# Routed experts in chunks of 416 tokens with the weights stationary

### What is the reference?

```python
def _moe_ref(x, w_gate, w_noise, noise, w1, w2):        # x: 1536 x 512, w1: 8 x 512 x 1024, w2: 8 x 1024 x 512
    logits = x @ w_gate
    noise_scale = np.log1p(np.exp(x @ w_noise))
    noisy_logits = logits + noise_scale * noise
    top2 = np.argpartition(-noisy_logits, 2, axis=1)[:, :2]
    ...
    for e in range(E):
        for k in range(2):
            mask = top2[:, k] == e
            h = np.maximum(x[mask] @ w1[e], 0.0)
            out[mask] += top2_w[mask, k, None] * (h @ w2[e])

def _moe2_ref(x, phi, w1, w2):
    logits = x @ phi
    # d: softmax of logits over the tokens, c: softmax over the slots
    slot_input = (d.T @ x).reshape(E, S_per_e, D)
    for e in range(E):
        slot_out[e] = np.maximum(slot_input[e] @ w1[e], 0.0) @ w2[e]
    return c @ slot_out.reshape(n_slots, D)
```

### Which lines change?

Each expert's tokens are laid out in chunks of 416, as four tiles of 104 rows. A chunk's four tiles are gathered into `rows`, transposed side by side into 416 columns, and now the weights are the stationary operand and the 416 tokens stream. The first layer's output then stands with the hidden units on the partitions, so the hidden rows are no longer transposed; ReLU and the split read it from PSUM directly. The second layer's output is copied to `y_t` and transposed back by tile before it is weighted, except for the last expert, whose second layer goes by tile with the tokens stationary. An expert with more than 416 tokens takes a second chunk. Gather and scatter have separate row buffers and separate index tiles, of four columns each. The raw weights share their place with their low part. The rows of x are stored to HBM during attention and no longer in routing; the first expert's quarters are loaded in the order 2, 3 (late in attention), 0, 1 (in routing). The routing's lists have 60 columns over all experts in place of 12 for each of eight. Four of the soft mixture's first matrices are loaded after the last but one expert's products are done.

The diff is cut to its core; removed lines of the experts' stage are left out where the listing above shows them.

```diff
@@ -47,10 +47,17 @@
         self.SLOTS = phi.shape[1]
         self.E2 = moe2_w1.shape[0]
         self.SPE = self.SLOTS // self.E2
+        self.TILES = 4
+        self.TILE = 104
+        self.CHUNK = self.TILES * self.TILE
+        self.CHUNKS = (2 * self.TOK + self.E * self.CHUNK) // self.CHUNK
+        self.COLS = self.CHUNKS * self.TILES
+        self.STEPS = -(-self.TOK // self.CHUNK) - 1
 
 
 
...
@@ -237,6 +244,12 @@
                 for h in range(2):
                     sp.dma_start(v_raw[unit % 2][:, h, :, :], vv[unit, :, h]).then_inc(v_loaded[unit % 2], 16)
 
+            def store_x(unit):
+                sp.wait_ge(x_done, 2 * unit + 2)
+                b, c = unit // (s.UNITS // s.B), unit % (s.UNITS // s.B)
+                rows = dram["x"][b * s.S:(b + 1) * s.S, c * P:(c + 1) * P].rearrange("(p t) n -> p t n", t=T)
+                sp.dma_start(rows, x_all[:, 1 + unit, :, :]).then_inc(shared.x_stored, 16)
+
             for unit in range(2):
                 load_raw(unit)
                 load_v(unit)
@@ -245,13 +258,15 @@
                 load_raw(unit)
                 sp.wait_ge(pv_done, 2 * (unit - 2) + 2)
                 load_v(unit)
-            for j in range(2):
-                shared.load_quarter(sp, w1, w2, 0, j)
+                store_x(unit - 2)
+            for q in (2, 3):
+                shared.load_quarter(sp, w1, w2, 0, q)
+            for unit in range(s.UNITS - 2, s.UNITS):
+                store_x(unit)
 
         @block.gpsimd
         def _(pool):
             make_constants(nc, pool, k, s, const_done)
-            pool.sem_inc(shared.cut_lo_sem, 2)
             g = nc.gpsimd
 
             def cut(unit, chunk):
...
@@ -617,18 +631,14 @@
 
         @block.sync
         def _(sp):
+            for q in (0, 1):
+                shared.load_quarter(sp, w1, w2, 0, q)
             sp.wait_ge(gate_clear, 1)
             sp.dma_start(wg[:, :, 0:E], w_gate.rearrange("(c p) e -> p c e", p=P)).then_inc(gate_loaded, 16)
             sp.dma_start(wg[:, :, E:2 * E], w_noise.rearrange("(c p) e -> p c e", p=P)).then_inc(gate_loaded, 16)
             sp.dma_start(nz[:, :, :].rearrange("p (b t) e -> p b (t e)", b=s.B),
                          noise.rearrange("(b p t) e -> p b (t e)", b=s.B, t=T)).then_inc(gate_loaded, 16)
-            for u in range(s.UNITS):
-                b, c = u // U4, u % U4
-                rows = dram["x"][b * s.S:(b + 1) * s.S, c * P:(c + 1) * P].rearrange("(p t) n -> p t n", t=T)
-                sp.dma_start(rows, x_all[:, 1 + u, :, :]).then_inc(x_stored, 16)
-            for j in range(2, 4):
-                shared.load_quarter(sp, w1, w2, 0, j)
-            sp.wait_ge(x_stored, 16 * s.UNITS)
+            sp.wait_ge(shared.x_stored, 16 * s.UNITS)
 
         @block.tensor
         def _(pe):
...
+            step(v.tensor_scalar(both(near), both(place), 1.0 / s.TILE, 0.5 / s.TILE - 0.5, ALU.mult, ALU.add))
+            step(v.tensor_scalar(both(near), both(near), ROUND, None, ALU.add))
+            step(v.tensor_scalar(both(col), both(near), ROUND, None, ALU.subtract))
+            step(v.scalar_tensor_tensor(both(part_of), both(col), -float(s.TILE), both(place), ALU.mult, ALU.add))
...
+    E, KC, FC, F, DM = s.E, s.KC, s.FC, s.F, s.DM
+    TT, TL, N = s.TILES, s.TILE, s.CHUNK
+    W1C = KC * F
+    QC = shared.quarter
+    GATHER = 16 * TT
...
+        shared.hold_second(ctx)
+        w_hi, w_lo = shared.w_hi, shared.w_lo
+        rows = sb("rows", [TL, TT, DM])
+        x_hi, x_lo = sb("x_hi", [P, KC, N], F32R), sb("x_lo", [P, KC, N], F32R)
+        h_hi, h_lo = sb("h_hi", [P, FC, N], F32R), sb("h_lo", [P, FC, N], F32R)
+        y_t = sb("y_t", [P, KC, N])
+        y_rows = sb("y_rows", [TL, TT, DM])
+        take, give = sb("take", [TL, TT], I32), sb("give", [TL, TT], I32)
         psum = ctx.enter_context(nc.psum_tensor("psum_c", [P, 8, 512], F32))
-        h_ps = [psum[:, j, :] for j in range(NC)]
-        x_ps = psum[:, 2, :].rearrange("p (c n) -> p c n", c=KC)
-        ht_ps = [psum[:, 3 + j, :].rearrange("p (c n) -> p c n", c=HF) for j in range(NC)]
-        y_ps = psum[:, 5, :]
-
-        raw_in, cut_hi, cut_lo = shared.raw_in, shared.cut_hi_sem, shared.cut_lo_sem
-        idx_link = sem("idx_link")
+        h_ps = [psum[:, j, 0:N] for j in range(2)]
+        x_ps = [psum[:, 2 + j, 0:N] for j in range(2)]
+        y_ps = [psum[:, 4 + j, 0:N] for j in range(2)]
+        back = [psum[0:TL, j, :] for j in (6, 7, 4, 5)]
+        TURN_AT = {0: (0,), 1: (1,), 3: (2, 3)}
...
+            regs = registers(sp, "sp")
+            sp.wait_ge(gathered, GATHER)
+            for e in range(1, E):
+                if e >= 2:
+                    n, off = chunk_range(sp, regs, e - 1)
+                    sp.wait_ge(y_done, off * KC)
+                sp.wait_ge(cut_lo, e * 4)
                 for q in range(4):
                     shared.load_quarter(sp, w1, w2, e, q)
+            n, off = chunk_range(sp, regs, E - 1)
+            sp.wait_ge(y_done, off * KC)
+            for u in range(shared.EARLY):
+                sp.dma_start(shared.soft_slots[u].rearrange("p (c n) -> p c n", c=KC), v1[u].rearrange("(c p) n -> p c n", p=P)).then_inc(shared.slot_loaded[u], 16)
 
         @block.gpsimd
         def _(pool):
+            regs = registers(pool, "pool")
+            n, off = chunk_range(pool, regs, E - 1)
+            total = off + n
+
+            def gather(t):
+                return nc.gpsimd.indirect_dma_start(out=rows[:, t, :], out_offset=None, in_=dram["x"],
+                                                    in_offset=bass.IndirectOffsetOnAxis(ap=take[:, t:t + 1], axis=0))
+
+            nc.gpsimd.tensor_copy(take[:, :], list_rows[0:TL, 0:TT]).then_inc(idx_ready, 1)
+            pool.wait_ge(idx_ready, 1)
+            for t in range(TT):
+                gather(t).then_inc(gathered, 16)
+            nc.gpsimd.indirect_dma_start(out=dram["y"], out_offset=bass.IndirectOffsetOnAxis(ap=k["dummy"][0:TL, 0:1], axis=0),
+                                         in_=k["zeros"][0:TL, :], in_offset=None, compute_op=ALU.add).then_inc(added, 16)
+            with pool.Fori(0, total) as i:
+                g = chunk_of(i)
+                pool.wait_ge(gathered, g * GATHER + GATHER)
                 pool.sem_inc(waits_over, 1)
+                nc.gpsimd.tensor_copy(take[:, :], list_rows[0:TL, ds(g * TT + TT, TT)]).then_inc(idx_ready, 1)
+                pool.wait_ge(idx_ready, g * 2 + 2)
+                pool.wait_ge(x_turned, g * KC + KC)
                 pool.sem_inc(waits_over, 1)
+                for t in range(TT):
+                    gather(t).then_inc(gathered, 16)
+                pool.wait_ge(added, g * GATHER + 16)
                 pool.sem_inc(waits_over, 1)
+                nc.gpsimd.tensor_copy(give[:, :], list_rows[0:TL, ds(g * TT, TT)]).then_inc(idx_ready, 1)
+                pool.wait_ge(idx_ready, g * 2 + 3)
+                for t in range(TT):
+                    pool.wait_ge((y_ok_a, y_ok_b)[t % 2], g * 2 + (t // 2 + 2))
+                    pool.sem_inc(waits_over, 1)
+                    nc.gpsimd.indirect_dma_start(out=dram["y"], out_offset=bass.IndirectOffsetOnAxis(ap=give[:, t:t + 1], axis=0),
+                                                 in_=y_rows[:, t, :], in_offset=None, compute_op=ALU.add).then_inc(added, 16)
+            pool.wait_ge(gathered, total * GATHER + GATHER)
+            pool.wait_ge(added, total * GATHER + 16)
 
         @block.tensor
         def _(pe):
+            regs = registers(pe, "pe")
+
+            def turn_x(g, c):
+                if c >= 2:
+                    pe.wait_ge(x_lo_ok, g * KC + (c - 1))
+                for t in range(TT):
+                    last = nc.tensor.transpose(x_ps[c % 2][:, t * TL:(t + 1) * TL], rows[:, t, c * P:(c + 1) * P], k["ident"][0:TL, 0:TL])
                 last.then_inc(x_turned, 1)
 
+            def product(out, par, at, a_hi, a_lo, first, last):
+                hi, lo = w_hi[par][:, at:at + P], w_lo[par][:, at:at + P]
+                nc.tensor.matmul(out, hi, a_hi, start=first, stop=False)
+                nc.tensor.matmul(out, lo, a_hi, start=False, stop=False)
+                return nc.tensor.matmul(out, hi, a_lo, start=False, stop=last)
+
+            def second_layer(g, par):
+                for d in range(KC):
+                    if d < 2:
+                        pe.wait_ge((y_ok_a, y_ok_b)[d], g * 2 + 1)
+                    else:
+                        pe.wait_ge(y_t_ok, g * KC + (d - 1))
+                    for f in range(FC):
+                        if d == 0 and f >= FC - 2:
+                            pe.wait_ge(h_lo_ok, g * FC + (f + 1))
+                        last = product(y_ps[d % 2], par, W1C + f * DM + d * P, h_hi[:, f, :], h_lo[:, f, :], f == 0, f == FC - 1)
+                    last.then_inc(y_done, 1)
+                    if d == 0:
+                        pe.wait_ge(gathered, g * GATHER + 2 * GATHER)
+                    for c in TURN_AT.get(d, ()):
```

(210 more changed lines are left out.)

282 lines of the change are left out of this document (48 added, 234 removed).

### Where does the old version spend its time?

How to read it: one execution, slowest core, us unless ns; L and a number is a source line. 1 busy time by engine, 2 the same in 40 slices (tenths; PEclk the granted TensorE clock), 3 DMA queues, 4 the chain that set the end, 5 groups by cost and what they waited for, 6 DMA issues and landing times. The chain is left out here.

```text
span 839.1 us, 11556 instructions
## 1 busy us (share of the span) xinstructions
PE 707.9 (84%) x3932; PEld 527.5 (63%) x3933; DVE 407.3 (49%) x630; ACT 326.9 (39%) x573; POOL 255.2 (30%) x374
## 2 busy tenths in 40 slices
PE   3899999999999704889898989989899899467757
PEld 2776676776776504668687868868687788343212
DVE  5677777677676285344535352545426222114102
ACT  5676676676676430333333331424224111021001
POOL 8852742743700441232323232232322222000000
PEclk9999999999999957899999899999999999778978
DMA  8302202202110620672717171545427521199993
GB/s 211 118 1 57 57 2 57 54 4 57 52 69 1 177 78 5 168 229 41 234 38 237 37 237 37 133 142 136 140 37 237 138 50 37 25 369 407 386 386 157
DMA packets 70190, 105.71 MB, mean 126 GB/s; under 512 B 29648, under 2 KB 37840, under 8 KB 69776
## 3 DMA queue, kind: packets, MB, share of 16 engines
q1 hardware_dynamic: 62400, 86.17, 30.6%
q0 software_dynamic: 7760, 19.14, 10.9%
HBM read 87.47 MB, written 17.83 MB: 125 GB/s over the span
## 5 line engine op out<-in xcount | busy, mean ns | idle before, releaser
L414 DVE TENSOR_REDUCE row_max<-psum_a 128x1 f32<-128x768 f32 x96 | 91.8, 956 | 49.9 <-PE psum_a L501 49.0
L1036 DVE TENSOR_TENSOR h_lo<-psum_c,h_hi 128x512 fp32r<-128x512 f32 x56 | 38.7, 692 | 157.5 <-ACT h_hi L1006 82.7
L329 ACT ACTIVATE probs<-psum_a,row_max 128x768 f32<-128x768 f32 x96 | 86.6, 903 | 33.4 <-DVE row_max L414 32.5
L501 PE MATMUL psum_a<-parts 96*128 96x384 f32 (+1 forms) x384 | 93.5, 366 | 3.1 <-DVE parts L392 3.0
L511 PE MATMUL psum_a<-ident,probs 128*128 128x128 f32 x576 | 82.1, 276 | 2.8 <-DVE p_t L418 2.5
L907 POOL DMA_INDIRECT y_sums<-y_rows,give x30 | 47.6, 1588 | 107.6 <-DVE y_rows L1056 104.8
L511 PEld LDWEIGHTS psum_a<-ident,probs 128*128 128x128 f32 x576 | 68.9, 141 | 10.2 <-DVE p_t L418 4.4
L501 PEld LDWEIGHTS psum_a<-parts 96*128 96x128 f32 (+1 forms) x384 | 64.0, 194 | 12.6 <-issue 8.4
L527 PE MATMUL psum_a<-p_t,soft_early 128*64 128x384 f32 x384 | 68.8, 494 | 0.4 <-issue 0.4
L1004 ACT ACTIVATE hid<-psum_c 128x512 f32<-128x512 f32 x28 | 16.8, 598 | 129.1 <-PE psum_c L938 129.1
L325 ACT ACTIVATE p_t<-psum_a 128x384 f32<-128x384 f32 x96 | 47.0, 489 | 37.6 <-PE psum_a L511 37.1
(11 more groups left out here) (238 smaller groups left out, 1427.6 us busy)
## 6 DMA issues: line engine op xcount, KB each, us to landing
w_raw<-in_moe_w SPq DMA_DIRECT2D x32, 1024.0 KB, 7.7
soft_slot<-in_moe_w SPq DMA_DIRECT2D x12, 2048.0 KB, 19.8
soft_early<-in_moe_w SPq DMA_DIRECT2D x8, 512.0 KB, 5.2
soft_early<-in_moe_w SPq DMA_DIRECT2D x2, 2048.0 KB, 11.5
y_sums<-zeros POOLq DMA_DIRECT2D x13, 256.0 KB, 4.0
soft_early<-in_q SPq DMA_DIRECT2D x16, 192.0 KB, 3.9
soft_early<-in_k SPq DMA_DIRECT2D x16, 192.0 KB, 4.1
soft_early<-in_v SPq DMA_DIRECT2D x16, 192.0 KB, 2.5
```

What stands on the lines that cost most here:

```text
L329: nc.scalar.activation(probs[step % RING][:, :, :], sc[step % 2], ACT.Exp, bias=row_max[:, step % 4:step % 4 + 1], accum_out=den[:, step % ...
L414: nc.vector.tensor_reduce(row_max[:, step % 4:step % 4 + 1], sc[step % 2], AX.XY, ALU.max, negate=True).then_inc(max_done, 1)
L501: last = nc.tensor.matmul(sc[step % 2][:, c, :], a[par][:, h, t * P:(t + 1) * P], b[par][:, h, c * HALF * P:(c + 1) * HALF * P], start=(i ...
```

### What were the times without the change?

| what | value |
|---|---|
| median of 3 runs | 849.32 us (843.87 to 850.49) |
| profiled execution: its own time, its span | 841.22 us, 839.1 us |
| TensorE busy | 707.9 us, 84% of the span |
| TensorE weight loads | 527.5 us, 63% |
| VectorE, ScalarE, GpSimd busy | 49%, 39%, 30% |
| h_lo from PSUM (L1036, two per tile) | 56 in all, 44 of them from 430 to 720 us |
| HBM read, written | 87.47 MB, 17.83 MB |
| first weight matrices loaded ahead into soft_early | 8 issues of 512 KB |

### What did the forecast say?

The prediction took TensorE's streamed columns to bound the experts' stage. Its terms, -15 (experts) +4 (first gather) -3 (lists) -7 (soft mixture) = -21 us, gave 828 us from the median of 849.3, range 810 to 842.

### What happened to the run time?

Change in run time: -6.6%.

The changed kernel takes 791.14 us, the median of 4 runs (787.28 to 793.55), against 846.73 us of the kernel before beside it (4 runs, 843.87 to 850.49): a ratio of 0.934, with a 95% interval of 0.928 to 0.940. The profiled execution took 792.17 us, its span is 790.4 us against 839.1. The medians differ by 55.6 us and the profiled spans by 48.7, since the profiled execution before (841.2 us) was quicker than the timed ones.

What follows compares the result with a forecast made beforehand.

Steps and rivals of the forecast that it cites:

- -15 (experts): Experts' stage: one chunk per expert takes 329 us against 343 at full clock, 15 us saved at the granted 0.95.
- +4 (first gather): Start of the experts' stage: the first chunk gathers and turns four tiles before it starts, 4 us more.
- -3 (lists): Routing: smaller routing lists give back 3 us.
- -7 (soft mixture): Soft mixture: two more 2 MB loads under the last expert, worth at most 11 us, counted as 7 us saved.
- TensorE stands still for nobody, so the streamed columns are the bound: Experts' stage before: a full-clock tile takes 12.3 us, matmuls of 512 columns 0.23 us apart, with no waiting by TensorE.
- forecast chunk of 40.8 us: Experts' stage: 192 matmuls of 416 columns 35.9 us, 32 transposes 2.9 and 2 us of waiting make 40.8 us.
- the 329: Experts' stage after the change: one chunk per expert, the last expert 3 us longer, 329 us in all.
- the 343: Experts' stage before the change: its time at full clock, 343 us, set against the forecast 329.
- pitch of 0.187 us: Experts' matmuls: each of 416 columns takes 0.187 us if the pitch goes by columns, 35.9 us per chunk.
- 2 us for copying and turning back: End of each expert chunk: an estimated 2 us of waiting where the last product is copied and turned back.
- the second matrices still wait for the slot inputs: Soft mixture: the reason given for counting 7 us from the early loads where at most 11 us was possible.
- The other side: Experts' stage: an expert over 416 tokens needs a nearly empty 41 us chunk, about 870 us; slower by over 1%: 0.13.

### Why was the prediction wrong?

I forecast 828 us and got 791.1: the direction held, the size did not. The sum was -15 (experts) +4 (first gather) -3 (lists) -7 (soft mixture) = -21 us, while the medians moved by 55.6 and the profiled spans by 48.7.

**The main cause: the gather no longer waits for the scatter-add.** It did not stand in my sum at all. In the kernel before, TensorE stood still seven times, 23.5 us in all, for rows that GpSimd gathered late because the gather came after the landing of the previous add. About 13 us more, by difference, passed at a lower granted clock after those stalls: the stage's 383.0 us are 28 tiles of 12.26 (343.3), 23.5 of stalls and 16.2 of lower clock, of which 3.4 belong to the first products (without the stalls the same tiles took 346.7). With the gather freed alone in the old kernel, tiles of 128 and all else kept, it took 806.5 us against 845.4 (ratio 0.953), TensorE had no such wait and the clock stayed full from 350 us on: 39 us. With the wait put back alone in the new kernel it took 821.6 us, 30 us more than without, and the waits for rows grew from 1.7 to 24.2 us. So 30 to 39 of the 55.6 us are this order of work, by whether it is changed last or first.

**The step that failed: "TensorE stands still for nobody, so the streamed columns are the bound".** I read it from one tile at full clock, 12.3 us, and had the stage's mean of 13.2 beside it. I put the difference of 0.9 us per tile down to the clock. It was the stalls, and the clock was their follower. In its place the runs show 23.5 us of waits for gathered rows, which TensorE's waits over the whole stage give in one line, and the 13 us of lower clock behind them.

**The columns: right in kind, 8 us too small.** The forecast chunk of 40.8 us took 39.6; the stage went from 346.7 us (old tiles, gather freed) to 324.1 (one wait of 1.7 in it), which is 22.6 less where I had 15. The new stage came out 5 us under the 329 that I had forecast for it, and the old tiles without stalls 3.4 over the 343 that I had taken for them. The pitch of 0.187 us was right (0.189). The changed kernel with tiles of 112 rows, 448 columns in place of 416, took 809.9 us, 19 more, as the columns ask. The 2 us for copying and turning back were too many: TensorE went from the fourth block of outputs through the next chunk's transposes to the turn back without a wait.

**The start: +1 forecast, +10 measured.** The four gathers and turns cost 3.7 us more (the first product came 11.2 us after the last list operation began, and now 15.0) and the shorter lists gave back 3.1; both terms were right. What I left out is 9.4 us ahead of them, up to the end of the choice of experts (300.25 and 309.61 us). Attention ended 0.8 us later. The gate weights then stood behind 2 MB of expert weights: TensorE waited 6.1 us for them where it had waited 1.9. Its granted clock was 0.51 from the first transposes to the end of that wait and 0.62 in the 6.6 us behind it, where the kernel before had 1.00. With the gate loaded first the first expert product came 5.9 us earlier (783.6 us in all, a gain that the intervals do not settle). Of the other 3.5 us, 0.8 is attention and 0.9 a longer pause of TensorE on entering routing (1.91 us in place of 0.99); the rest I have not traced.

**The soft mixture: -7 forecast, +0.2 measured.** I priced two more early matrices by the rate of the stream. But the stream has two halves: the second matrices go into the places of the first, so they start when the first product is done, and that stands at the end of the softmax chain, 49 us after the experts before and 51 after. The last one landed 49.2 and 47.5 us later. The changed kernel with two loaded ahead in place of four took 787.8 us (ratio 0.929, against 0.934 with four, intervals overlapping): nothing lost. The sentence that "the second matrices still wait for the slot inputs" was in the prediction; I took a third off the term for it, and it made the whole term zero.

**The other side**, a second and nearly empty chunk for an expert with more than 416 tokens, did not come: there were eight chunks.

**Why the add was late** has two causes: one is shown by a run, the other is read from the timelines. With nearly all of the weight stream left out of the old kernel (experts 1 to 7 on old weights) the stalls fell from 23.5 to 9.9 us and the time to 816.6 against 842.0. Of the 9.9, 4.5 us are one stall beside the soft mixture's loads, which that kernel keeps. The other four stalls, 5.5 us, coincide with VectorE's 4.5 us split of the weights, during which a GpSimd copy of 128 indices takes 1.8 to 2.3 us in place of 0.18; no run moved the split. By the Trainium skill ("DMA: Bandwidth & Descriptors", Queues, rings and completion order) each DMA engine takes turns between its queues by the packet, so a small transfer shares with a large stream. The trace agrees in the effect, with 7.6 us to land in place of 5.0; it does not show the turns. By the Trainium skill ("SBUF — State Buffer", SBUF: two separate sides) a VectorE instruction with two SBUF inputs and a GpSimd instruction that reads SBUF lock one pair of ports against each other for a whole instruction. The trace agrees, since the first long copy ended at 368.93 us and the split at 368.89.

### What carries over to other kernels?

When a stage's mean per tile is above the tile that you read at full clock, ask for the waits of the bottleneck engine over the whole stage before blaming the clock: a stall of 3 us per weight change is hidden in a busy share of 94%. Never let a prefetch stand behind the landing of a write-back in an engine's program order; here that order alone cost 30 to 40 us, with 12 us tiles as with 40 us chunks, because a longer tile also issues its write-backs later. Price a load moved ahead by the event that frees the next place, not by its bytes, and put small loads that a stage needs first in front of the large ones in the same queue (here that brought the first expert product 5.9 us forward; whether the whole kernel gains is not settled).

### What did the hardware show that I had not expected?

Short stalls cost no clock here, and the loss after the longer ones is uneven. In the kernel before all seven stalls have windows of 10 us with a granted clock of 0.71 to 0.95 at or behind them; they last 2.9 to 4.0 us. In the changed kernel with the wait put back, the stalls of 1.75 and 1.29 us left the clock at 1.00, and those of 2.7 us and more had windows of 0.66 to 0.96. In the old kernel without the weight stream four stalls of 1.2 to 1.8 us left it at 1.00, and the one of 4.5 us had windows of 0.95 and 0.88. The lock between VectorE and GpSimd works the other way too: in routing a VectorE operation on 12 elements per partition took 4.40 us while GpSimd split weights (4.5 us), and one on 88 took 4.00 beside the next such split, where others of their size take 0.2 to 0.3. Two such operations stand on the path to the first expert in both kernels.
